# First expert's weights split by ScalarE and VectorE inside attention, in quarter pieces, in place of GpSimd

### What is the reference?

```python
# attention: local window of 96 plus 8 global keys, with a distance bias
scores = scale * np.matmul(q, k.transpose(0, 1, 3, 2))      # q, k, v: (2, 8, 768, 64)
scores = np.where(keep, scores - slopes * dist, -1e9)
attn = softmax(scores) @ v                                  # -> x: (2, 768, 512)
# experts: e is the token's own argmax, or the previous token's expert
h = np.maximum(x[b, s] @ w1[e], 0.0)                        # w1: (8, 512, 1024)
out[b, s] = p[e] * (h @ w2[e])                              # w2: (8, 1024, 512)
# mix
k = np.maximum(xk @ w_k, 0.0); v = k * k @ w_v
r = 1.0 / (1.0 + np.exp(-(xr @ w_r)))
return r * v
```

### Which lines change?

GpSimd no longer splits the first expert's weights. ScalarE writes w_hi and VectorE writes w_lo, a quarter piece (128 x 256) at a time: ScalarE one quarter behind the exp of each block pair from g = 12 to 43, VectorE the same quarter in the next block pair, so 32 quarters each. SyncE loads pieces 5 to 7 behind the loads of head pair 2, not behind those of head pair 3, and its loop is written out. The dense path, taken for other windows, splits all quarters behind attention; it does not run with these inputs.

```diff
@@ -446,6 +446,10 @@
             return bias[:, hh, hp % 2 * (P + WIN):(hp % 2 + 1) * (P + WIN)]
 
         PAIRS = B * QT
+        SPLIT_FROM = PAIRS
+
+        def quarter(i):
+            return slice(i * PIECE // 4, (i + 1) * PIECE // 4)
         LAG_T, LAG_PV = 2, 3
 
 
@@ -564,12 +568,13 @@
             reload_qk(0, 1)
             reload_v0(0)
             load_first(range(2, 5))
-            with sp.Fori(1, HP - 1) as hp:
+            for hp in range(1, HP - 1):
                 reload_qk(hp, 0)
                 load_v1(hp)
                 reload_qk(hp, 1)
                 reload_v0(hp)
-            load_first(range(5, PIECES))
+                if hp == 1:
+                    load_first(range(5, PIECES))
             load_v1(HP - 1)
 
 
@@ -666,13 +671,6 @@
                 pool.dma_start(mu_sb[:, 1, :], mu_r.rearrange("(c p) -> p c", p=P)).then_inc(small_in, 16)
 
 
-            for n in range(PIECES):
-                pool.wait_ge(w_in[n], 16)
-                nc.gpsimd.tensor_copy(w_hi[0][:, piece(n)], raw[:, piece(n)]).then_inc(first_hi, 1)
-                pool.wait_ge(first_hi, n + 1)
-                nc.gpsimd.tensor_tensor(out=w_lo[0][:, piece(n)], in0=raw[:, piece(n)], in1=w_hi[0][:, piece(n)], op=ALU.subtract).then_inc(w_split[n], 1)
-
-
             for kb in range(BLOCKS):
                 pool.wait_ge(block_done, (HP - 1) * BLOCKS + kb + 1)
                 pool.dma_start(x_rows[1 + kb * CT:1 + (kb + 1) * CT, :].rearrange("(i p) d -> p i d", p=P),
@@ -805,6 +803,11 @@
                 act.wait_ge(x_turned, j + 1)
                 nc.scalar.activation(xt[:, j, :, :], x_bank(j).rearrange("p (d t) -> p d t", d=DK), ACT.Copy).then_inc(xt_set[0], 1)
 
+            def first_hi_part(i):
+                if i % 4 == 0:
+                    act.wait_ge(w_in[i // 4], 16)
+                nc.scalar.activation(w_hi[0][:, quarter(i)], raw[:, quarter(i)], ACT.Copy).then_inc(first_hi, 1)
+
             def windowed_heads(hp):
                 for s in range(PAIRS):
                     cols = win_cols(s % QT)
@@ -816,6 +819,8 @@
                         set_qk_t(hp + 1, 0, TURN_NEXT[s])
                     for hh in range(2):
                         exp_unit(hp * UNITS + 2 * s + hh, 2 * s + hh, cols, prob_w[:, (hp * PAIRS + s) % 3, hh, 0:cols])
+                    if 0 <= hp * PAIRS + s - SPLIT_FROM < 4 * PIECES:
+                        first_hi_part(hp * PAIRS + s - SPLIT_FROM)
                     if s == 6 and hp < HP - 1:
                         set_bias(hp + 1)
 
@@ -851,6 +856,8 @@
                 dense_pair(HP - 1, True)
                 for s in sorted(EARLY_X):
                     set_xt(EARLY_X[s])
+                for i in range(4 * PIECES):
+                    first_hi_part(i)
 
 
             def set_lgt(g):
@@ -1081,6 +1088,12 @@
                     dve.wait_ge(x_turned, j + 1)
                     nc.vector.tensor_copy(xt[:, j, :, :], x_bank(j).rearrange("p (d t) -> p d t", d=DK)).then_inc(xt_set[1], 1)
 
+            def first_lo_part(i):
+                dve.wait_ge(first_hi, i + 1)
+                low = tt(w_lo[0][:, quarter(i)], raw[:, quarter(i)], w_hi[0][:, quarter(i)], ALU.subtract)
+                if i % 4 == 3:
+                    low.then_inc(w_split[i // 4], 1)
+
             def window_pass():
                 for g in range(HP * PAIRS):
                     hp, s = g // PAIRS, g % PAIRS
@@ -1099,6 +1112,8 @@
                         set_probs_t(g - LAG_T)
                     if g % CH == 0 and g >= 2 * CH:
                         window_block(g // CH - 2)
+                    if 0 <= g - 1 - SPLIT_FROM < 4 * PIECES:
+                        first_lo_part(g - 1 - SPLIT_FROM)
                 for g in range(HP * PAIRS - LAG_T, HP * PAIRS):
                     set_probs_t(g)
                 for q in range(HP * BLOCKS - 2, HP * BLOCKS):
@@ -1135,6 +1150,8 @@
                 base[0] = linked[0]
                 with dve.Fori(0, HP) as hp:
                     dense_pair(hp)
+                for i in range(4 * PIECES):
+                    first_lo_part(i)
             linked[0] = base[0] + HP * 2 * BLOCKS
             set_xt()
 
```

### What did one profiled run look like?

One profiled execution on the slowest core, in us unless ns is written; L12 is line 12 of the kernel. 1 busy time (PEld: TensorE's weight loads), 2 busy tenths in 40 slices (PEclk: granted clock), 3 DMA queues, 4 the chain that ended last, 5 costly groups with the idle time before them and its releaser, 6 DMA issues.

```text
span 520.6 us, 9210 instructions
## 1 busy us (share of the span) xinstructions
PE 502.8 (97%) x2884; PEld 428.2 (82%) x2885; DVE 330.0 (63%) x686; ACT 258.5 (50%) x577; POOL 149.2 (29%) x200
## 2 busy tenths in 40 slices
PE   6999999899599999999999999999999999999997
PEld 6788888786488888888888888889889889989985
DVE  2677777766765274829283974658388368459691
ACT  3767576553064282827374865557333362352410
POOL 7066002511033122232221232305153153234300
PEclk9899999999699999999999999999999999999999
DMA  9998556862038146556574894221003002000101
GB/s 157 274 248 174 117 118 178 260 266 101 23 112 313 40 167 236 192 211 237 184 244 160 281 398 170 74 71 60 2 1 122 1 1 89 32 0 0 62 0 62
DMA packets 71862, 70.76 MB, mean 136 GB/s; under 512 B 51008, under 2 KB 51024, under 8 KB 71824
## 3 DMA queue, kind: packets, MB, share of 16 engines
q1 hardware_dynamic: 65232, 54.60, 34.5%
q0 software_dynamic: 3824, 12.35, 6.7%
q10 hardware_dynamic: 2768, 3.35, 2.1%
HBM read 58.74 MB, written 11.54 MB: 135 GB/s over the span
## 4 chain that ended last, share of the span: by engine, by line
PE 90%; DVE 4%; issue 2%; SPq 2%; DMA 1%; ACT 0%; DVEq 0%; ACTq 0%
PE bank_a L1636 10%; PE bank_a L1638 10%; PE bank_a L1637 10%; PE bank_c L1636 8%; PE bank_c L1638 8%; PE bank_c L1637 8%; PE bank_b L1638 4%; PE bank_b L1637 4%; PE bank_b L1636 4%; PE bank_b L1459 4%; PE bank_c L1473 4%; PE bank_b L1666 3%; PE bank_c L1472 3%; PE bank_a L1449 2%; PE bank_t L1412 2%
## 5 line engine op out<-in xcount | busy, mean ns | idle before, releaser
L1266 DVE TENSOR_TENSOR w_lo<-mix_w,w_hi 128x1024 fp32r<-128x1024 f32 x64 | 74.6, 1217 | 0.3 <-ACT w_hi L875 0.2
L875 ACT ACTIVATE w_hi<-mix_w 128x1024 fp32r<-128x1024 f32 x64 | 64.2, 1062 | 12.0 <-issue 12.0
L1636 PE MATMUL bank_c<-w_hi,hid_hi 128*128 128x512 f32 x128 | 52.8, 412 | 0.0
L794 ACT ACTIVATE region<-region,neg_max 128x256 f32<-128x256 f32 (+1 forms) x96 | 46.0, 482 | 12.3 <-DVE neg_max L1049 12.2
L1636 PE MATMUL bank_a<-w_hi,xe_hi 128*128 128x512 f32 x128 | 51.4, 402 | 0.0
L1638 PE MATMUL bank_a<-w_hi,xe_lo 128*128 128x512 f32 x128 | 50.1, 392 | 0.0
L1638 PE MATMUL bank_c<-w_hi,hid_lo 128*128 128x512 f32 x128 | 50.1, 391 | 0.0
L1637 PE MATMUL bank_a<-w_lo,xe_hi 128*128 128x512 f32 x128 | 49.9, 390 | 0.0
L1637 PE MATMUL bank_c<-w_lo,hid_hi 128*128 128x512 f32 x128 | 49.9, 390 | 0.0
L726 POOL DMA_INDIRECT y_tokens<-region,row_out x17 | 24.9, 1462 | 72.4 <-ACT region L915 71.4
L1287 DVE TENSOR_TENSOR hid_lo<-bank_b,hid_hi 128x512 fp32r<-128x512 f32 x32 | 22.1, 692 | 35.5 <-ACT hid_hi L908 18.1
(11 more groups left out here) (312 smaller groups left out, 1221.7 us busy)
## 6 DMA issues: line engine op xcount, KB each, us to landing
mix_w<-in_moe_w SPq DMA_DIRECT2D x64, 512.0 KB, 5.8
region<-in_q SPq DMA_DIRECT2D x16, 192.0 KB, 4.0
region<-in_v SPq DMA_DIRECT2D x16, 192.0 KB, 2.8
x_rows<-x_tok POOLq DMA_DIRECT2D x4, 768.0 KB, 6.3
out<-region SPq DMA_DIRECT2D x12, 256.0 KB, 2.2
region<-in_k SPq DMA_DIRECT2D x15, 192.0 KB, 4.3
region<-y_tokens ACTq DMA_DIRECT2D x9, 256.0 KB, 2.9
mix_w<-in_moe_w_k SPq DMA_DIRECT2D x4, 512.0 KB, 6.6
```

The source lines that it names most:

```text
L794: nc.scalar.activation(src, src, ACT.Exp, bias=neg_max[:, c:c + 1], scale=-1.0, accum_out=row_sum[:, c:c + 1]).then_inc(probs_ready, 1)
L875: nc.scalar.activation(w_hi[s][:, piece(n)], raw[:, piece(n)], ACT.Copy).then_inc(w_hi_split, 1)
L1266: tt(w_lo[s][:, piece(n)], raw[:, piece(n)], w_hi[s][:, piece(n)], ALU.subtract).then_inc(w_split[n], 1)
L1636: mm(out, lhs[0], rhs[0], start=first, stop=False)
```

### What were the times without the change?

| | us |
|---|---|
| time, median of 3 (lowest, highest) | 525.51 (521.56, 527.18) |
| profiled execution, its own time | 522.27 |
| span of the profiled execution | 520.6 |
| mean granted TensorE clock | 0.987 |
| busy: PE, PEld, DVE, ACT, POOL | 502.8, 428.2, 330.0, 258.5, 149.2 |

### Did it help?

The kernel now needs 0.58% more time.

| | before | after |
|---|---|---|
| median of 20 runs, us | 522.85 | 526.00 |
| lowest, us | 521.31 | 524.60 |
| profiled execution, its own time, us | 522.27 | 524.77 |
| span of it, us | 520.6 | 522.7 |
| busy DVE, ACT, POOL, us | 330.0, 258.5, 149.2 | 337.7, 267.5, 122.3 |

The changed kernel takes 1.0058 of the time before by the fast runs of both (95% interval 1.0038 to 1.0077), about 3.0 us more; the two medians are 3.15 us apart. The three runs of before that the prediction had gave 525.51 us; over 20 runs its median is 522.85 us.

The account below looks back on a forecast made before the run. The prediction took TensorE to bound attention, with VectorE's slack deciding. To 525.5 us it added 2.7 us for the quarters and took off 1.7 us for GpSimd's interference, giving 526.5 us, range 521 to 532 us.

Parts of the forecast that it names:

- What bounds attention: Attention, 35 to 102 us: TensorE bounds it, busy 12.26 of 12.30 us; VectorE's slack, 0.47 us a pair, decides.
- Cost of one quarter: Attention: a quarter split takes at least 0.30 us on VectorE and 0.27 on ScalarE, rather about 0.4 us.
- Where it hurts: Where a finished block is divided, VectorE runs without a gap; a quarter there delays the next bias or copy.
- The term that was mis-sized: Attention: 0.5 us lost per six block pairs to the added quarters, about 2.7 us in all.
- A term that was missing: Attention: the prediction's sum has no term for handing over quarters by semaphore between ScalarE and VectorE.
- its quarters fit: Attention: ScalarE with its quarters needs 11.3 us of 12.30 us per six block pairs, so they fit on average.
- What came back from GpSimd: Attention: without GpSimd's splits in VectorE's way, 0.55 + 1.18 = about 1.7 us comes back.
- The rest of the kernel: Behind attention nothing moves, as routing needs the splits only near 123 us; earlier loads of pieces 5 to 7 cost nothing.
- The sum: Whole kernel: 525.5 + 2.7 - 1.7 = 526.5 us, range 521 to 532 us; within 1% 0.76.
- TensorE's order absorbs all quarters in VectorE's gaps: Rival in attention: only GpSimd's interference goes, giving 523.8 us; no chance of its own given.
- each quarter shows in full on two busy engines: Rival in attention: 32 x 0.2 us or more is added, giving 531 us; slower by over 1% had 0.15.

### Why was the prediction right in direction and too small in size?

The change moved the splitting of the first expert's weights from GpSimd to ScalarE and VectorE, 32 quarter pieces on each. The main cause of the slower time is the place of VectorE's quarter subtractions in its instruction order, above all those done in even block pairs: they stand ahead of copies of turned probabilities for which TensorE then has to wait. Over thirty block pairs of attention VectorE's quarters cost 3.2 us (65.24 us with VectorE's quarters alone, 62.06 us with none, 65.25 us in the changed kernel). With all 32 subtractions kept, and only the sixteen of the even block pairs moved behind the next pair's bias, the thirty took 61.88 us.

- **What bounds attention.** The prediction held that TensorE bounds the stretch and that VectorE's slack decides. The first was right: the granted clock was 1.00 and TensorE was busy 24.27 of 26.12 us. The second holds only as slack at a place: VectorE was busy 22.75 of 26.12 us with the quarters where they hurt, and 22.39 of 24.78 us where they didn't.
- **Cost of one quarter.** It was estimated at about 0.4 us on each engine; the trace shows 0.417 us on VectorE and 0.404 us on ScalarE. Back to back on VectorE a quarter puts off the next instruction by 0.33 us. The Trainium skill, page "VectorE: DVE Perf Modes", section "The TRN2 errata — SBUF-src ops pay a fixed extra latency per instruction", gives (N + 151) / 0.96 ns for a float32 addition of two tensors, which is 424 ns for 256 columns; the trace agrees for these subtractions, with 417 ns.
- **Where it hurts.** The prediction said that VectorE runs without a gap where a finished block is divided, and that a quarter there delays the next bias or copy. For the division of an even block pair that was right: there TensorE's wait for the copy grew from 0.48 to 0.81 us. For that of an odd block pair it was not, by itself: five quarters that still stood directly behind such divisions cost nothing visible when the others were moved (24.78 us for twelve block pairs, 24.83 us with no quarters). There the trouble begins with the next even pair's quarter on top, as TensorE's wait of 0.52 us at 85.49 us of the changed kernel shows; with no quarters at all its only long waits for VectorE in the same twelve block pairs were 0.51 and 0.48 us, both behind an even pair's division:

```profile
89.21 0.63 PE L1480 MATMUL bank_b<-ident,region 128*128 128x128 f32 x4 [0.51 <-DVE region L1083]
...
101.63 0.63 PE L1480 MATMUL bank_b<-ident,region 128*128 128x128 f32 x4 [0.48 <-DVE region L1083]
```

- **The term that was mis-sized.** Half a microsecond per six block pairs was assumed, without a row for it. Measured are 3.2 / 5 = 0.64 us, by turns about 0.57 and 0.74 us (12.99 and 13.13 us for six block pairs, against 12.42 and 12.39 us with no quarters). It is near 2 x 0.33 us, for the two divisions in six block pairs, but that agreement is chance, as one of the two costs nothing by itself. With only the ten quarters directly behind divisions kept, 22 block pairs lost 2.23 us against 2.61 us with all; about 0.6 us of the 2.23 us came from a wait that this kernel added.
- **A term that was missing.** ScalarE and VectorE now hand over quarters by semaphore in each block pair; the prediction put this at nothing. With this handing over alone, and no split work anywhere, twelve block pairs took 24.81 us, against 24.59 us in the kernel before where GpSimd was idle: 0.2 us per twelve, some 0.6 us over the thirty. Which of the waits takes it was not settled. The gross cost over the thirty is so 3.8 us, not 2.7.
- **ScalarE.** The prediction judged that its quarters fit. Right: with its 32 quarters alone the thirty took 62.05 us, with none 62.06 us. ScalarE stood in the changed kernel's chain of waits nevertheless, and was no cause.
- **What came back from GpSimd.** 1.7 us was forecast, from two stretches with GpSimd's pieces that took 0.55 and 1.18 us more than a clean one. The 1.18 us are borne out: when the last three pieces were moved to another stretch, that stretch rose by 0.68 us and the old one fell to 24.59 us. Of the 0.55 us, 0.37 us are seen: the six block pairs from 26.82 us on took 12.69 us with GpSimd's pieces and 12.32 us in the kernel with no splits. The accounts nearly close: 3.8 - 1.7 = 2.1 us over the 36 block pairs from 26.8 us on, and 77.57 us against 75.50 us were measured.
- **The rest of the kernel.** No move behind attention and no cost of the earlier loads were forecast. Right as far as the spans go: the distance is 2.20 us at the end of attention and 2.1 us at the end of the span, and the new order of loads alone gave 0.9987 of the time before (0.9952 to 1.0023).
- **The sum.** It said 1.0 us slower, on 525.51 us; measured are about 3.0 us, on 522.85 us. The time of 526.0 us lies beside the forecast 526.5 us only since the time before was read from three runs, 2.7 us above the later median: that is luck. The spans of the two profiled executions differ by 2.1 us, the medians by 3.15 us. Of the rest 0.4 us lies outside the span from the first to the last instruction, 2.07 us in the changed kernel's profiled execution and 1.67 us in the other. The other 0.65 us comes from which executions were profiled: that of the changed kernel is 1.2 us under its median, that of before 0.6 us. What makes the 0.4 us is open.
- **The rivals.** One was that TensorE's order absorbs all quarters in VectorE's gaps. The kernel with the moved quarters shows that this could be had: the slots were there, the change did not use them. The other, that each quarter shows in full on two busy engines, was given as 531 us; at its own 0.2 us a quarter the sum is 525.5 + 6.4 - 1.7 = 530.2 us. It is refuted, as ScalarE's quarters cost nothing and VectorE's 0.1 us on average.

### What carries over to other kernels?

Before work is slipped into an engine's idle share, find the instruction in its order behind which the engine really waits: 0.4 us in a gap is free, and the same 0.4 us ahead of the instruction that another engine waits for added 0.33 us to that wait. Where an engine is some 77% busy (VectorE before the change, 9.47 of 12.30 us) and its work is in a fixed order, look at each place of a period in the timeline, not at the sum of the stretch. Then move the work and measure again: here a place that looked dangerous, behind the division of an odd block pair, turned out to be harmless by itself. Taking a helper engine out pays only what its interference was, here about 1.7 us.

### What did the runs show of the hardware?

A tiny VectorE instruction was held until GpSimd's subtraction ended. In the kernel before, VectorE's 128 x 6 addition took 1.63 us, where it takes 0.16 us alone, and ended with GpSimd's subtraction:

```profile
92.13 2.35 POOL L673 TENSOR_TENSOR w_lo<-mix_w,w_hi 128x1024 fp32r<-128x1024 f32 x1
92.88 1.63 DVE L1059 TENSOR_SCALAR row_rec<-row_sum 128x6 f32<-128x6 f32 x1
```

With GpSimd's last three pieces moved forward it happened again, and again the addition ended with a subtraction of GpSimd (67.08 + 2.35 = 69.43 us):

```profile
68.34 1.12 DVE L1060 TENSOR_SCALAR row_rec<-row_sum 128x6 f32<-128x6 f32 x1
```

It was held about 1.47 us in the one case and 0.96 us in the other, and the three pieces cost 1.18 and 0.68 us. Other VectorE instructions beside a GpSimd subtraction kept their length (416 ns for the bias, 644 ns for the copy), so the cost depends on which instruction meets it, and when. The Trainium skill, page "GPSIMD Engine Reference", section "1. Specifications", says that GpSimd shares its SBUF interfaces with VectorE, with contention for instructions in a 2-port mode or with two SBUF inputs; the trace agrees as to contention and shows that it falls on single instructions, and as the addition reads one tensor and a constant, the second condition doesn't fit it; no trace here shows whether it ran in such a mode.

TensorE's granted clock fell in the middle of attention in the profiled execution of the kernel with ten of VectorE's quarters: in two stretches of 5.4 us, from 65.26 and 92.81 us on, it was 0.68 and 0.69 on average and 0.50, its lower level of 1.2 GHz, in their middle. Two block pairs took 5.38 us there in place of 3.77 us. Ahead of both stood the longest waits of TensorE for VectorE in attention in any of the traces from 26 us on, 1.14 and 1.15 us; the clock stayed at 1.00 behind one of 0.81 us in the same place of the changed kernel, and behind one of 0.98 us at 96.77 us in the kernel before. Two cases show no more than that they came together, and what sets it off was not settled.
